# Linear attention in front of two feed-forward layers: the numerators computed transposed

### What is the reference?

```python
def phi(x):                       # q, k, v: 4 x 8 heads x 576 tokens x 64; w_phi: 64 x 128
    proj = x @ w_phi
    proj = proj - max(abs(proj), axis=-1)
    return concatenate([exp(proj), exp(-proj)], axis=-1)
q_p, k_p = phi(q), phi(k)
kv  = einsum('bhsf,bhsd->bhfd', k_p, v)        # key sums
z   = sum(k_p, axis=2)
num = einsum('bhsf,bhfd->bhsd', q_p, kv)
den = einsum('bhsf,bhf->bhs', q_p, z) + 1e-06
x   = num / den                                # 2304 tokens x 512
h = x @ w_in;  g = where(h > 0, h, exp(min(h, 0)) - 1);  x = g @ w_out
h = x @ w_in2; g = h * clip(h + 3, 0, 6) / 6;            x = g @ w_out2
```

### What does the change do?

The roles in the numerators' product are exchanged. The key sums (64 columns) stand beside the sum of features repeated 64 times, and both together are the stationary 128x128 weights; the query features move, 288 columns at a time. The result has the 64 numerators of a head on one half of the partitions and its denominator, repeated 64 times, on the other, with tokens along the columns. ScalarE copies the denominators to the numerators' half and adds the small constant; VectorE takes their reciprocals and multiplies, straight into `xT`. The transposes of x and ScalarE's store are gone, `keep_kv` makes two copies, and the second head's tokens are laid out with the short group first. The second head's numerators use the PSUM area of the queries' transposes.

```diff
-            kv = sb("kv", [P, 2, 2, kv_cols])
-            den = sb("den", [P, 2, tiles + 1])
-            x_rows = sb("x_rows", [P, tiles + 1, 2, head_dim])
+            kv = sb("kv", [P, 2, 4, head_dim])
+            den = sb("den", [P, seq])
...
-        num_ps = qn_ps[:, 2 * BANK:4 * BANK].rearrange("p (h n) -> p h n", h=2)
+        num_ps = (qn_ps[:, 2 * BANK:4 * BANK], qT_ps)
+        n_half = seq // 2
...
-            def keep_xT(p):
-                act.wait_ge(xT_ps_ok, p + 1)
-                at = (p % k_tiles) * n_tok + (p // k_tiles) * seq
-                nc.scalar.activation(xT[:, bass.ds(at, seq)], qT_ps[:, 0:seq], ACT.Copy).then_inc(xT_ok, 1)
+            def keep_den(p, h):
+
+                act.wait_ge(num_ok, 2 * p + h + 1)
+                nc.scalar.activation(dens()[rows_of(h), :, :], nums(h)[rows_of(1 - h), :, :], ACT.Copy,
+                                     bias=DEN_EPS).then_inc(den_ok, 1)
...
                 q_features(p - 1, 1)
-                k_features(p)
-                keep_xT(p - 1)
+                keep_den(p - 1, 0)
+                k_features(p, den_after_first=True)
                 q_features(p, 0)
...
             def normalise(p, h):
 
                 n = 2 * p + h + 1
-                nums = num_ps[:, h, 0:tiles * kv_cols].rearrange("p (t c) -> p t c", c=kv_cols)
-                tails = ((slice(0, tail), tiles * kv_cols), (slice(tail, P), (tiles + 1) * kv_cols))
-                dve.wait_ge(num_ok, n)
-                if h == 0:
-                    for rows, at in tails:
-                        nc.vector.tensor_scalar(den[rows, 0, tiles:tiles + 1],
-                                                num_ps[rows, 0, at + head_dim:at + kv_cols], DEN_EPS, None, ALU.add)
-                nc.vector.tensor_scalar(den[:, h, 0:tiles], nums[:, :, head_dim], DEN_EPS, None, ALU.add
-                                        ).then_inc(den_ok, 1)
+                at = (p % k_tiles) * n_tok + (p // k_tiles) * seq
+                rows = rows_of(h)
                 dve.wait_ge(den_ok, n)
-                some = slice(0, tiles + 1 - h)
-                nc.vector.reciprocal(den[:, h, some], den[:, h, some]).then_inc(rden_ok, 1)
+                nc.vector.reciprocal(den[rows, :], den[rows, :]).then_inc(rden_ok, 1)
                 dve.wait_ge(rden_ok, n)
-                if h == 0:
...
-                nc.vector.tensor_tensor(x_rows[:, 0:tiles, h, :], nums[:, :, 0:head_dim],
-                                        den[:, h, 0:tiles].unsqueeze(2).to_broadcast([P, tiles, head_dim]),
-                                        ALU.mult).then_inc(x_rows_ok, 1)
+                nc.vector.tensor_tensor(xT[rows, bass.ds(at, seq)].rearrange("p (a n) -> p a n", a=2), nums(h)[rows, :, :],
+                                        dens()[rows, :, :], ALU.mult).then_inc(xT_ok, 1)
...
-                nc.vector.tensor_copy(kv[:, :, :, :].rearrange("p a b c -> p (a b c)"),
-                                      kv_ps[:, 0:4 * kv_cols]).then_inc(kv_sb_ok, 1)
+                sums = kv_ps[:, 0:4 * kv_cols].rearrange("p (s h c) -> p s h c", s=2, h=2)
+                nc.vector.tensor_copy(kv[:, :, 0::3, :], sums[:, :, :, 0:head_dim]).then_inc(kv_sb_ok, 1)
+                nc.vector.tensor_copy(kv[:, :, 1:3, :], sums[:, :, :, head_dim:kv_cols].to_broadcast([P, 2, 2, head_dim])
+                                      ).then_inc(kv_sb_ok, 1)
...
             keep_c11(0)
             keep_c22(0)
+            d_low(0)
             normalise(last_pair, 0)
-            d_low(0)
             keep_c12(0)
             clip(0)
-            normalise(last_pair, 1)
             keep_c11(1)
             activate(0)
+            normalise(last_pair, 1)
...
             def numerators(p, h):
 
-                pe.wait_ge(qT_phi_ok, 2 * p + h + 1)
+                pe.wait_ge(qT_phi_ok, 2 * p + 2 if h else 2 * p + 1)
                 if h == 0:
-                    pe.wait_ge(kv_sb_ok, p + 1)
-                for t in range(tiles + 1 - h):
...
-                        last = nc.tensor.matmul(num_ps[:, h, cols], qT_phi[:, sign, at * P:(at + 1) * P],
-                                                kv[:, sign, heads, :].rearrange("p h c -> p (h c)"),
-                                                start=(sign == 0), stop=(sign == 1))
+                    pe.wait_ge(kv_sb_ok, 2 * (p + 1))
+                for half in range(2):
+                    at = h * seq + half * n_half
+                    for sign in range(2):
+                        last = nc.tensor.matmul(nums(h)[:, half, :], kv[:, sign, 2 * h:2 * h + 2, :].rearrange("p a c -> p (a c)"),
+                                                qT_phi[:, sign, at:at + n_half], start=(sign == 0), stop=(sign == 1))
                 last.then_inc(num_ok, 1)
-
-            def transpose_x(p):
-                pe.wait_ge(x_rows_ok, 2 * (p + 1))
-                pe.wait_ge(qT_phi_ok, 2 * (p + 1))
-                for t in range(tiles + 1):
-                    last = nc.tensor.transpose(qT_ps[:, t * P:(t + 1) * P],
-                                               x_rows[:, t, :, :].rearrange("p h d -> p (h d)"), ident[:, :])
-                last.then_inc(xT_ps_ok, 1)
...
                 project(p, 1)
                 if first:
                     warm_up(WARM_UP)
-                else:
-                    transpose_x(p - 1)
                 key_values(p, 0)
```

More of the change, by code:

```diff
@@ L206, in build @@
         rden_ok = sem("rden_ok")
-        x_rows_ok = sem("x_rows_ok")
         kv_sb_ok = sem("kv_sb_ok")
-        xT_ps_ok = sem("xT_ps_ok")
         xT_ok = sem("xT_ok")
@@ L248, in groups_of, with nums, dens, rows_of @@
             return ps[:, 0:groups * feat].rearrange("p (a f) -> p a f", f=feat)
+        def nums(h):
+            return num_ps[h].rearrange("p (a n) -> p a n", a=2)[:, :, 0:n_half]
+        def dens():
+            return den[:, :].rearrange("p (a n) -> p a n", a=2)
+        def rows_of(h):
+            return slice(h * head_dim, (h + 1) * head_dim)
         def x_block(x):
@@ L413, in first_x_sums @@
             def first_x_sums():
-                pool.wait_ge(xT_ok, 2 * k_tiles)
+                pool.wait_ge(xT_ok, 2 * 2 * k_tiles)
                 add = nc.gpsimd.tensor_tensor
@@ L481, in _, with k_features @@
             act.dma_start(w_bd[:, :], w_phi[:, :]).then_inc(const_in, 16)
-            def k_features(p):
+            def k_features(p, den_after_first=False):
                 for sign in range(2):
+                    if sign == 1 and den_after_first:
+                        keep_den(p - 1, 1)
                     if used(2 * (p - 1) + sign + 1):
@@ L516, in xo_split @@
                 else:
-                    act.wait_ge(xT_ok, k_tiles * 2 if x == 0 else n_pairs)
+                    act.wait_ge(xT_ok, 2 * k_tiles * 2 if x == 0 else 2 * n_pairs)
                 if k in (T2, T1, T3, T4):
@@ L629, in _ @@
             q_features(last_pair - 1, 1)
-            k_features(last_pair)
-            keep_xT(last_pair - 1)
+            keep_den(last_pair - 1, 0)
+            k_features(last_pair, den_after_first=True)
             w_split(2, 0)
@@ L639, in _ @@
             d_split(0)
+            keep_den(last_pair, 0)
             keep_c21(0)
             gate(0)
+            keep_den(last_pair, 1)
             tap(1, 0)
@@ L646, in _ @@
             keep_c21(1)
-            keep_xT(last_pair)
             w_split(3, 0)
@@ L703, in _ @@
             nc.vector.memset(v_ones[0:tail, 2 * tiles + 1, head_dim:kv_cols], 0.0).then_inc(pads_ok, 1)
-            nc.vector.memset(x_rows[tail:P, tiles, :, :], 0.0).then_inc(pads_ok, 1)
             def split_hi(p, w):
@@ L801, in x_sums @@
                 else:
-                    dve.wait_ge(xT_ok, n_pairs)
+                    dve.wait_ge(xT_ok, 2 * n_pairs)
                 if x > 1:
@@ L1006, in key_values @@
                     if used(p):
-                        pe.wait_ge(kv_sb_ok, p)
+                        pe.wait_ge(kv_sb_ok, 2 * p)
                 pe.wait_ge(k_phi_ok, 2 * p + sign + 1)
@@ L1023, in transpose_q @@
                     if used(p):
-                        pe.wait_ge(xT_ok, p)
+                        pe.wait_ge(xT_ok, 2 * p)
                 else:
@@ L1031, in numerators @@
             def numerators(p, h):
-                pe.wait_ge(qT_phi_ok, 2 * p + h + 1)
+                pe.wait_ge(qT_phi_ok, 2 * p + 2 if h else 2 * p + 1)
                 if h == 0:
-                    pe.wait_ge(kv_sb_ok, p + 1)
-                for t in range(tiles + 1 - h):
-                    heads = slice(h, h + 1) if t < tiles else slice(0, 2)
-                    at = h * (tiles + 1) + t
-                    cols = slice(t * kv_cols, (t + heads.stop - heads.start) * kv_cols)
+                    pe.wait_ge(kv_sb_ok, 2 * (p + 1))
+                for half in range(2):
+                    at = h * seq + half * n_half
                     for sign in range(2):
```

(28 more changed lines are left out.)

### What does the profiler show before the change?

How to read it: one execution, slowest core, us unless ns; L and a number is a source line. 1 busy time by engine, 2 the same in 40 slices (tenths; PEclk the granted TensorE clock), 3 DMA queues, 4 the chain that set the end, 5 groups by cost and what they waited for, 6 DMA issues and landing times.

```text
span 973.9 us, 15493 instructions
## 1 busy us (share of the span) xinstructions
PE 965.3 (99%) x6210; PEld 917.1 (94%) x6210; DVE 533.9 (55%) x705; ACT 407.4 (42%) x541; POOL 89.5 (9%) x68
## 2 busy tenths in 40 slices
PE   8999999999999999999999999999999999999998
PEld 8999999999999999999999999999999999999997
DVE  5666776657776643446444576756634245433332
ACT  4344445545444542325333264545543234333322
POOL 2222276530000000000000000000000000000000
PEclk9999999999999999999999999999999999999999
DMA  5222222372857583535445236585875563536411
GB/s 158 82 75 57 70 81 81 102 284 87 311 232 274 211 342 138 233 144 213 174 183 208 116 141 220 223 298 205 318 281 199 222 234 131 230 143 279 152 54 66
DMA packets 45605, 176.59 MB, mean 181 GB/s; under 512 B 23408, under 2 KB 23536, under 8 KB 33264
## 3 DMA queue, kind: packets, MB, share of 16 engines
q1 hardware_dynamic: 45408, 175.65, 48.2%
q10 hardware_dynamic: 144, 0.20, 0.1%
HBM read 124.98 MB, written 50.86 MB: 181 GB/s over the span
## 4 chain that ended last, share of the span: by engine, by line
PE 93%; DVE 4%; ACT 2%; issue 1%; DMA 0%; DVEq 0%; ACTq 0%
PE out_ps L1107 39%; PE up_ps L1080 34%; PE qn_ps L1041 6%; PE kv_ps L1012 6%; PE proj_ps L980 5%; PE qn_ps L1028 2%; PE kv_ps L1015 1%; PE qn_ps L1050 1%; ACT g_hi L568 1%; DVE g_lo L856 1%; DVE w_ring L831 0%; DMA qk_raw<-qk 0%; DVE d_ring L841 0%; ACT t_up L556 0%; DVE t_up L865 0%
## 5 line engine op out<-in xcount | busy, mean ns | idle before, releaser
L1107 PE MATMUL out_ps<-g_hi,d_ring 128*128 128x512 f32 (+1 forms) x1536 | 381.7, 336 | 0.0
L1080 PE MATMUL up_ps<-xo_hi,w_ring 128*128 128x384 f32 x1344 | 374.0, 335 | 1.6 <-DVE h_up L878 0.8
L1107 PEld LDWEIGHTS out_ps<-g_hi,d_ring 128*128 128x128 f32 x1536 | 273.1, 189 | 30.0
L1107 PE MATMUL out_ps<-g_lo,d_ring 128*128 128x512 f32 (+1 forms) x768 | 257.7, 336 | 0.0
L1080 PEld LDWEIGHTS up_ps<-xo_hi,w_ring 128*128 128x128 f32 x1344 | 247.4, 188 | 3.6 <-issue 3.5
L1080 PE MATMUL up_ps<-xo_lo,w_ring 128*128 128x384 f32 x672 | 225.6, 336 | 0.0
L1107 PEld LDWEIGHTS out_ps<-g_lo,d_ring 128*128 128x128 f32 x768 | 145.0, 189 | 15.4
L575 ACT ACTIVATE taps<-up_ps 128x384 f32<-128x384 f32 x144 | 70.6, 490 | 193.3 <-PE up_ps L1080 193.1
L1080 PEld LDWEIGHTS up_ps<-xo_lo,w_ring 128*128 128x128 f32 x672 | 126.2, 188 | 0.0
L856 DVE TENSOR_TENSOR g_lo<-t_up,g_hi 128x1536 fp32r<-128x1536 f32 x48 | 84.4, 1759 | 49.8 <-ACT g_hi L568 49.8
L883 DVE TENSOR_TENSOR h_up<-taps,up_ps 128x384 f32<-128x384 f32 x48 | 26.6, 553 | 116.5 <-PE up_ps L1080 116.5
(11 more groups left out here) (91 smaller groups left out, 913.7 us busy)
## 6 DMA issues: line engine op xcount, KB each, us to landing
w_ring<-up_split SPq DMA_DIRECT2D x32, 1792.0 KB, 7.8
d_ring<-down_split SPq DMA_DIRECT2D x32, 1024.0 KB, 7.8
up_split<-w_ring SPq DMA_DIRECT2D x16, 1792.0 KB, 6.7
down_split<-d_ring SPq DMA_DIRECT2D x16, 1024.0 KB, 8.9
qk_raw<-qk SPq DMA_DIRECT2D x32, 320.0 KB, 3.9
w_raw<-w_up SPq DMA_DIRECT2D x16, 512.0 KB, 8.8
d_raw<-w_down SPq DMA_DIRECT2D x16, 512.0 KB, 6.9
v_ones<-v SPq DMA_DIRECT2D x16, 320.0 KB, 3.6
```

What stands on the lines that cost most here:

```text
L1080: last = nc.tensor.matmul(up_ps[:, bank, 0:HALF], w_ring[:, q % RING, s, cols], o[:, b, k, :], start=(first and m == 0), stop=(m == 5), sk ...
L1107: last = nc.tensor.matmul(out_ps[:, at:at + piece.stop - piece.start], d_ring[:, q % RING, s, r, cols], g[:, q % 2, r, piece], start=(i == ...
```

### How fast was the old version?

| what | value |
|---|---|
| time, median of 3 runs | 975.75 us (975.75 to 975.77) |
| profiled execution: its own time, its span | 975.73 us, 973.9 us |
| busy in the span: PE, DVE, ACT, POOL | 965.3, 533.9, 407.4, 89.5 us |
| 26 to 120 us (attention alone): PE, DVE, ACT busy | 94.00, 64.66, 38.75 us of 94 |
| granted TensorE clock, that stretch | 1.00 |
| L737 DVE, largest magnitude of a row, 128x1152 | 1358 ns |
| L710 DVE, copy of the input, 128x640 | 489 ns |
| L778 DVE, copy of the key sums, 128x260 | 428 ns |
| L509 ACT, store of x, 128x576 | 651 ns |

### What was predicted before the run?

TensorE bounded the kernel before; VectorE was to bound it after. Fifteen periods at +9.5 us (143 us) plus 7 us for the last pair, on 975.75 us, gave about 1126 us, range 1085 to 1165.

### What happened to the run time?

Slower: a run takes 12.4% more time than it did.

The changed kernel takes 1096.29 us (median of 4 runs, 1096.12 to 1099.07) against 975.76 us: a ratio of 1.1242, 95% interval 1.1222 to 1.1261, so 120.5 us more. The profiled execution took 1096.39 us, its span is 1094.3 us.

The account below looks back on a forecast made before the run.

Parts of the forecast that it names:

- TensorE would lose its place as the limit: Per pair of heads: VectorE, at about 19.2 us of work against TensorE's 12.97 us, becomes the limit.
- small TensorE gain: Per pair: removing the transposes of x saves 0.57 us, numerators stay about 4 us; TensorE alone saves some 0.6 us.
- the price of a reciprocal: VectorE's reciprocal over 576 elements per head: 8 to 10 ns an element, 5 to 6 us a head.
- The rest of a pair: Everything in a pair's period besides its two reciprocals: about 12.1 us, out of a forecast near 22.5 us.
- VectorE's other work: Per pair on VectorE: four passes at 1.36, two splits at 0.49, two multiplications at 0.75, two copies at 0.42 us.
- Its waits: VectorE's waiting: about 1 us between pairs for transposes and next projection, 0.7 us for first denominators; TensorE's restart adds more.
- The forecast's own terms, 20.9 and 2 us: Pair period: VectorE's work plus waits makes 20.9 us; TensorE's slow restart adds about 2 us; taken as near 22.5 us.
- the pairs' main part: The stretch of pairs before the feed-forward layers: fifteen periods, each 9.5 us longer, give 143 us.
- TensorE would run at half speed after idling: Transposes and projection after some 8 us idle a pair: records at twice the later spacing, about 2 us added.
- The last pair's reciprocals between the first feed-forward steps: Where the last pair interleaves with the feed-forward layers: its two reciprocals were allowed 7 us.
- The way to the other side: Long reciprocals at 1 ns an element: VectorE about 10 us a pair, TensorE stays limit, 966 us; faster 0.09.

### Why was the prediction right in direction, and where its size was off?

The main cause is VectorE's reciprocal. Denominators that used to be 4 or 5 elements to a row fill rows of 576, two 3.75 us reciprocals run in every pair, and VectorE, which had about a third of its time free, becomes the limit: a pair takes 20.5 us where TensorE needed 13.0 us. With a plain copy in place of each reciprocal, which leaves the division out and all else of the change as it is, the kernel took 973.0 us instead of 1096.3 us: 123 us go with that operation, the whole loss and a little more.

- That TensorE would lose its place as the limit was right. Its busy time from 26 to 120 us fell from 94.0 to 63.6 us, and it waited up to 6.1 us a pair for VectorE. The forecast of a small TensorE gain (0.6 us a pair) was right too: with copies, its period is 12.40 us against 12.97 us.
- The step that was mis-sized is the price of a reciprocal: 8 to 10 ns an element, 5 to 6 us a head. It measured 3747 ns for 576 elements, or (3747 - 191) / (576 - 5) = 6.2 ns an element. The forecast took the slope from rows of 4 and 5 elements, 181 and 191 ns. That step of 10 ns is no noise: in the kernel before every 5-element record took 190 to 192 ns and every 4-element one 179 to 182 ns. But the step of one element is not the slope of a long row; why the two differ stays open. The lower end, 8 ns, has no row behind it, and the sum used 9 ns (5.2 us). The two reciprocals were therefore counted 2.9 us a pair too high.
- The rest of a pair was put near 12.1 us (22.5 less two times 5.2) and measured 13.0 us (20.47 less 7.5). VectorE's other work came out as forecast, 8.5 us against 8.8 us (it is busy 16.0 us of the pair from 116.53 us on). Its waits were put too low, 4.5 us against 3.3 us: that for transposes and projection alone took 3.3 us, and gaps between dependent VectorE instructions, 0.4 us behind the first reciprocal, were left out. The forecast's own terms, 20.9 and 2 us, add up to 22.9 us and not to the 22.5 us it went on with.
- The two errors partly cancel: 20.47 us measured where 22.5 us were forecast, 108.6 us lost in the pairs' main part where 143 us were forecast. That the time still fell between the 1085 and 1165 us that were named is partly luck: with the reciprocal priced right and all else of the sum as it stood (19.6 us a pair), the forecast would have been some 1082 us.
- That TensorE would run at half speed after idling, and add about 2 us a pair, was right: its projections start 0.21 us apart after the idle stretch, at a granted clock of 0.50, and 0.115 us apart later. Filling that stretch with useless products held the granted clock at 0.995 and took 1.74 us off each pair, 24.7 us in all. The Trainium skill, page "TensorE: Matmul & The Clock Gate", section "What's actually happening", gives the array two speeds, 1.2 and 2.4 GHz; the granted clock and these two spacings agree with the pair of them.
- The last pair's reciprocals between the first feed-forward steps cost 12.0 us where 7 us were allowed: the stretch from the first feed-forward product to the first product of the second matrix grew from 23.9 to 35.9 us, and with copies it is 24.3 us. The two reciprocals stand on the chain of waits for 7.4 us of it, about what was allowed; the rest, among it a granted clock of 0.86 from 310 to 350 us, was not counted.
- The way to the other side, a fixed cost of short reciprocals and 1 ns an element for long ones, did not come about: a 64x576 multiplication took 0.755 us beside the reciprocal's 3.747 us.

Merging the two heads' reciprocals into one over all 128 partitions gave 1070 us, 26.3 us less than the change as it was made. It removes 3.75 us of VectorE's work a pair and puts 1.9 us of waiting in, and so shortens the pair by 1.7 us, less than half of the work it takes away.

### What carries over to other kernels?

Repeating a small divisor so that a layout fits multiplies the work of the division by the repetition along a row: here 4 or 5 reciprocals a row became 576, at 6.2 ns each, to save 0.57 us of transposes on another engine. Before moving work off the limiting engine, add up a period of the engine that receives it, with operations priced from rows of like length; a slope drawn from two short rows is only good for the order of size. And an engine that begins to wait may get slower as well: after its idle stretches TensorE ran at half its clock, and keeping it busy won back 1.74 us a pair.

### What did the runs show of the hardware?

- A reciprocal on VectorE costs about 6.2 ns for each element along a row, and as much on 64 partitions as on 128: 3747 ns for 64x576, 3753 ns for 128x576, while a multiplication of 64x576 takes 755 ns. The Trainium skill, page "VectorE: DVE Perf Modes", section "First, the fixed hardware budget", says that reciprocals run by iterative division with a repeat count of 8; it gives no time for one, and the trace shows only that an element costs several times that of a multiplication.
- A VectorE copy within SBUF of 64x576 took 451 to 457 ns before GpSimd took on its extra work and up to 2006 ns beside it: nine copies that began while a GpSimd operation ran ended 0.30 to 0.33 us after it. The reciprocals of the changed kernel stayed between 3735 and 3751 ns throughout, also the one that began at 185.34 us, while a GpSimd operation (185.31 to 187.14 us) ran.
- TensorE idle for 6.1 us in every pair of 20.5 us came back at a granted clock of 0.50, and its transposes and projection took 4.27 us; with 24 products of the identity in that stretch they took 2.54 us, at a granted clock of 1.00.
